# Attention and two gated layers on one core: x turned one step later, the first mask made before the first low part of the queries

## Chip, core and metric

One of the eight cores of a Trainium2 chip runs the whole program. The metric is the device time of one execution in microseconds (us), lower is better; a kernel's time is the median of its timed runs.

## What is computed

Attention over 2 x 8 heads of 768 x 64 with sinks and a window, then a spatially gated layer, then a token and channel mixing layer; all matrices are float32. Cut to its lines:

```python
# attention: n_sink = 4 and window = 128 come as input values
scores = np.matmul(q, k.transpose(0, 1, 3, 2)) / np.sqrt(D)
keep = (pos[None, :] < n_sink) | ((rel >= 0) & (rel < window))      # rel = row - column
a = softmax(np.where(keep, scores, -1e9));  x = a @ v               # heads side by side: (2, 768, 512)
# gated layer
h = relu(x @ w_in);  u, v = h[..., :512], h[..., 512:]
x = (u * (w_spatial @ normalise(v) + b_spatial[:, None])) @ w_out
# mixing layer
u = x + (relu(x^T @ w_tok1) @ w_tok2)^T
out = u + relu(u @ w_ch1) @ w_ch2
```

## The kernel before

Each engine runs a list of its own; semaphores tie the lists together. The attention stage goes by numbered steps n, one head of one tile of 128 rows in each: step n scores head n (tile t = n // 8, 12 tiles, 96 heads), and the work that follows on it comes a fixed number of steps later. A float32 product is made of rounded high parts and low remainders, so keys, queries, weights and x are split: ACT makes high parts (k_high, q_high, weight_high, x_high), POOL the low parts of keys and weights, DVE those of queries (q_first for the two halves of the first four heads, q_low after that) and of x (x_low).

In a step PE scores the head into one of two score banks; DVE adds the mask and takes the least (mask_scores, L830); ACT takes exponentials (exps, L649). Each odd step PE turns a pair of heads' probabilities by transposes into one of two turn banks (turn_pair, L1052); even pairs are copied to p_t by ACT (L665), odd ones by DVE (pair_out, L838). Behind an odd pair the sink columns of its group are turned too (turn_sinks, L1060), for tiles that are not the first or second of a batch. Four steps after the odd pair `values` multiplies with v (L1088, and L1098 for sinks), and DVE's x_out divides by the sums into x_nat. When both halves of a tile's x are there, PE turns it in four transposes (turn_x, L1068), ACT makes x_hi of it (x_high, L680) and DVE x_lo (x_low, L857), and the tile is ready for the first layer.

Into the steps from 16 on are dealt "first units", the matmuls of x with w_in (L1013 to L1015): v units of a tile, 512 wide, and u units of three tiles, 384 wide, each in four quarters. The table WINDOWS gives the units of every eight steps; v of tile t begins at step 8 (t + 2). With one unit in a window a quarter falls on every second step (the odd ones), with two on each, with three on odd steps two, one of them behind the turned pair.

Turns take the two banks in the order of the list TURNS, and each waits until the turn two places before it has been copied out:

```python
def wait_turn_bank(n):
    kind, m = TURNS[n - 2]
    if kind == "pair" and m % 2 == 0: pe.wait_ge(pt_act, m // 2 + 1)
    if kind == "pair" and m % 2 == 1: pe.wait_ge(pt_dve, m // 2 + 1)
    if kind == "sink": pe.wait_ge(pt_sink, sink_n[m] + 1)
    if kind == "x": pe.wait_ge(x_lo_ready, m + 1)
```

At the start SP and ACT issue the first loads; the first four heads' keys and queries come in halves of two heads (s_first_k, s_first_q, then s_k[0], s_q[0]). The mask of the first tile is made by DVE in first_mask from indices that POOL lays out and the two parameters (par_i), in four instructions (L794, L795, L797, and L783 which writes the mask); L807 to L809 (later_keeps, step 3) make what ACT turns into the masks of later tiles. After the parameters, before those four, DVE makes q_first(0). When the attention stage ends, the other layers follow on PE unit by unit, and the weights' loads wait for PE's progress.

Of the kernel before, what the change touches and what calls it, by code (L numbers as in the profile page):

```python
# [23 lines left out]
B, H, S, D = 2, 8, 768, 64  # L24
# [24 lines left out]
VALUE_LAG = 4  # L49
# [9 lines left out]
def turn_step(m):  # L59
    return 2 * m + 1 + TURN_LAG  # L60


def value_step(m):
    return 2 * (m | 1) + 1 + VALUE_LAG


def x_turn_step(t):
    return H * t + H - 1 + VALUE_LAG + 2


GENERAL_STEP = H
# [129 lines left out]
def build(nc, qT, kT, kS, vL, vS_in, w_in, w_sp, b_sp, w_out, w_t1, w_t2, w_c1, w_c2, rel, key, params,  # L201
          gqT, gkT, gvL, outT):
    with ExitStack() as ctx:
        def sem(name):
            return ctx.enter_context(nc.semaphore(name))
# [4 lines left out]
        def at(name, col, shape, dt=F32):  # L210
            return nc.alloc_sbuf_tensor_at(name, [P] + shape, dt, offset=base + 4 * col)
# [6 lines left out]
        q_raw = at("q_raw", A_Q_RAW, [2, 512])  # L218
# [79 lines left out]
        s_first_k, s_first_q = sem("first_keys_loaded"), sem("first_queries_loaded")  # L298
# [6 lines left out]
        scored, masked_ready, exped = sem("scored"), sem("masked_ready"), sem("exped")  # L305
# [91 lines left out]
        def load_flag(eng):  # L397
            eng.wait_ge(s_general, 1)
            return eng.value_load(general[0:1, 0:1], min_val=0, max_val=1)
# [8 lines left out]
        def _(sp):  # L408
# [47 lines left out]
                        replace_x((g - 3) // 2)  # L456

            sp.dma_start(k_raw[:, 0, 0:256], kT[0, :, 0:256]).then_inc(s_first_k, 16)
            sp.dma_start(k_raw[:, 0, 256:512], kT[0, :, 256:512]).then_inc(s_k[0], 16)
            sp.dma_start(q_raw[:, 0, 256:512], qT[0, :, 256:512]).then_inc(s_q[0], 16)  # L460
            load_qk(1)
# [57 lines left out]
        def _(pool):  # L519
# [22 lines left out]
            def sinks_prepare(b):  # L542
                pool.wait_ge(s_ks, 16 * (b + 1))
                if b:
                    pool.wait_ge(scored, b * NT * H)
                pool.tensor_scalar(k_hi[:, :, P:P + SINKS], ks_raw[:, :, :], 1.0, 1.0, ALU.mult, ALU.mult).then_inc(ks_high_done, 1)
                pool.wait_ge(ks_high_done, b + 1)
                pool.tensor_tensor(k_lo[:, :, P:P + SINKS], ks_raw[:, :, :], k_hi[:, :, P:P + SINKS], ALU.subtract)\
                    .then_inc(ks_ready, 1)
# [49 lines left out]
        def _(act):  # L599
# [104 lines left out]
                    ins.then_inc(g_pt_ready, 1)  # L704

            act.dma_start(par_i[:, :], params).then_inc(s_par, 16)
            act.dma_start(q_raw[:, 0, 0:256], qT[0, :, 0:256]).then_inc(s_first_q, 16)
            for half in range(2):
                k_first(half)
                q_first(half)  # L710
# [63 lines left out]
        def _(dve):  # L774
            steps = [0]

            def done(ins):
                steps[0] += 1
                ins.then_inc(s_mask, 1)
                dve.wait_ge(s_mask, steps[0])  # L780

            def to_mask(at_, keep, w):
                return dve.tensor_scalar(masks[:, at_:at_ + w], keep[:, 0:w], -MASKED, MASKED, ALU.mult, ALU.add)  # L783

            def first_mask():
                dve.wait_ge(s_const, 2)
                done(dve.tensor_scalar(diag_keep, rel_sb, 0.0, None, ALU.is_ge))
                dve.wait_ge(s_par, 16)
                dve.tensor_copy(par_f[:, 0:4:2], par_i[:, 0:4:2])
                done(dve.tensor_copy(par_f[:, 1:4:2], par_i[:, 1:4:2].bitcast(I32)))  # L790
                done(dve.scalar_tensor_tensor(out=par, in0=par_f[:, 1:4:2], scalar=4294967296.0, in1=par_f[:, 0:4:2],
                                              op0=ALU.mult, op1=ALU.add))
                q_first(0)
                dve.tensor_scalar(sink_keep, key_sb, par[:, 0:1], None, ALU.is_lt)  # L794
                done(dve.scalar_tensor_tensor(out=diag_keep, in0=rel_sb, scalar=par[:, 1:2], in1=diag_keep,  # L795
                                              op0=ALU.is_lt, op1=ALU.mult))
                done(dve.tensor_tensor(first_keep, diag_keep, sink_keep, ALU.max))  # L797
                done(to_mask(MASK_FIRST, first_keep, P))
# [12 lines left out]
            def q_first(half):  # L811
                cols = slice(256 * half, 256 * half + 256)
                dve.wait_ge(q_high_done, half + 1)
                dve.scalar_tensor_tensor(out=q_st[D:P, 0, cols], in0=q_raw[D:P, 0, cols], scalar=-float(D) ** -0.5,
                                         in1=q_st[D:P, 0, cols], op0=ALU.mult, op1=ALU.subtract).then_inc(q_ready, 1)
# [38 lines left out]
            def x_low(t):  # L854
                part, i = divmod(t, 3)
                dve.wait_ge(x_hi_ready, t + 1)
                dve.tensor_tensor(x_lo[part % 2][:, :, P * i:P * i + P],  # L857
                                  tr_bank[turn_index[("x", t)] % 2][:, :].rearrange("p (k c) -> p k c", c=P),
                                  x_hi[part % 2][:, :, P * i:P * i + P], ALU.subtract).then_inc(x_lo_ready, 1)
# [10 lines left out]
            def normalise(t):  # L870
                a = t % 2
                dve.wait_ge(rstd_out, t + 1)
                dve.tensor_scalar(v_sb[:, a, :], v_sb[:, a, :], mv[:, 2 * a:2 * a + 1], rstd[:, a:a + 1],
                                  ALU.subtract, ALU.mult).then_inc(normed, 1)
# [36 lines left out]

            dve.memset(ones[:, :].bitcast(F32), 1.0).then_inc(s_ones, 1)
            first_mask()
            q_first(1)
            for n in range(N_STEP + 4):
                if n == GENERAL_STEP:
                    with dve.If(load_flag(dve) == 1):
                        dve.wait_ge(g_const, 32)
                        dve.memset(tile_at, 0.0).then_inc(g_zero, 1)
                        dve.memset(minus_at, 0.0).then_inc(g_zero, 1)  # L920
                        dve.wait_ge(g_zero, 2)
                        with dve.Fori(0, HEADS * NT) as t:
                            general_tile(t)
                if n < N_HEAD:
                    mask_scores(n)
                for m in range(1, N_PAIR, 2):
                    if turn_step(m) == n:
                        pair_out(m)
                for g in range(N_GROUP):
                    if value_step(2 * g + 1) == n - 1:  # L930
                        x_out(g)
                for t in range(TILES):
                    if x_turn_step(t) == n - 1:
                        x_low(t)
                if n == 1:
                    q_low(1)
                if n % 4 == 2 and 2 <= n // 4 + 1 < N_GROUP:
                    q_low(n // 4 + 1)
                if n == 3:
                    later_keeps()  # L940
                if n == 5:
                    general_flag()
                for t in range(TILES):
                    if MOMENTS_AT[t] == n:
                        moments(t)
                    if NORMAL_AT[t] == n:
                        normalise(t)
# [389 lines left out]
```

## Time and profile before

| what | us |
|---|---|
| median of three runs | 500.52 (499.12 to 501.57) |
| the profiled execution | 500.64 |
| its span, first to last instruction | 498.8 |
| PE busy, of the span | 482.5 (97%) |
| DVE, ACT, POOL busy | 210.0, 176.2, 156.4 |

The page gives each engine's busy time, what ended its idle time ("releaser"), and the chain of work that ended last. PE carries 93% of that chain, so time is to be found where PE stands idle: 498.8 - 482.5 = 16.3 us, nearly all before 170 us, since from 200 to 400 us PE is busy throughout. Ends of matmuls are modelled, so PE's start-to-start times are firmer than its busy times.

### The profile page before, as it was taken

To read this page: it belongs to the slowest core of one execution; us is meant where nothing else is said; L and a number is where in the kernel's file an instruction comes from. 1 tells how busy PE (TensorE), PEld (TensorE's weight loads), DVE (VectorE), ACT (ScalarE), POOL (GpSimd) and SP (SyncE) were. 2 spreads that over 40 slices of the span, in tenths; PEclk is the share of its full clock that TensorE was granted. 3 is DMA by queue.
4 is the path that set the end of the run, shared out by engine and by line. 5 is a ranking of instruction groups with operands and counts; after the bars stand their busy time and mean duration, and the time that the engine had idled before them with its cause. 6 is when DMAs were issued, how large, how long until landed. Compare 5 with 4: busy or idle time off the path is not lost.

```text
span 498.8 us, 7945 instructions
## 1 busy us (share of the span) xinstructions
PE 482.5 (97%) x3054; PEld 414.5 (83%) x3054; DVE 210.0 (42%) x530; ACT 176.2 (35%) x367; POOL 156.4 (31%) x164
## 2 busy tenths in 40 slices
PE   5899999999999999999999999999999999999997
PEld 4777878888887999998888998888888888888885
DVE  6777776876675317653221332131131121311312
ACT  5888775776674331212441231001100100100110
POOL 4544552642342579505005069950000000000000
PEclk8699999999999999999999999999999999999999
DMA  6755324433201333201002023410020000200002
GB/s 189 248 172 152 106 89 116 130 121 94 85 24 49 95 102 107 68 1 57 23 1 85 0 85 104 129 42 0 1 85 1 0 1 0 85 0 0 1 0 84
DMA packets 19624, 34.08 MB, mean 68 GB/s; under 512 B 2304, under 2 KB 5376, under 8 KB 19584
## 3 DMA queue, kind: packets, MB, share of 16 engines
q1 hardware_dynamic: 19296, 33.42, 21.6%
q8 instruction: 25, 0.41, 0.4%
q10 hardware_dynamic: 288, 0.13, 0.1%
q14 instruction: 15, 0.12, 0.1%
HBM read 30.39 MB, written 3.15 MB: 67 GB/s over the span
## 4 chain that ended last, share of the span: by engine, by line
PE 93%; DVE 3%; issue 1%; DMA 1%; ACT 1%; DVEq 0%; ACTq 0%
PE bank L1013 25%; PE bank L1015 25%; PE bank L1014 25%; PE bank L1088 5%; PE bank L1052 4%; PE bank L1028 3%; PE bank L1029 2%; PE bank L1068 1%; PE bank L1098 1%; DVE p_t L838 1%; PE bank L1255 1%; DMA q_raw<-qT 1%; DVE masked L830 1%; DVE q_st L819 0%; ACT probs L649 0%
## 5 line engine op out<-in xcount | busy, mean ns | idle before, releaser
L1002 DVE SCALAR_TENSOR_TENSOR hch_lo<-bank,hch_hi 128x512 fp32r<-128x512 f32 x36 | 24.9, 691 | 153.8 <-ACT hch_hi L771 153.8
L771 ACT ACTIVATE hch_hi<-bank 128x512 fp32r<-128x512 f32 x36 | 21.5, 598 | 169.0 <-PE bank L1015 169.0
L649 ACT ACTIVATE probs<-masked,small 128x288 f32<-128x288 f32 (+1 forms) x96 | 48.9, 511 | 32.4 <-DVE small L830 30.8
L1015 PE MATMUL bank<-up_hi,wc_lo 128*128 128x512 f32 x144 | 56.0, 389 | 0.0
L1014 PE MATMUL bank<-up_lo,wc_hi 128*128 128x512 f32 x144 | 56.0, 389 | 0.0
L1013 PE MATMUL bank<-up_hi,wc_hi 128*128 128x512 f32 x144 | 56.0, 389 | 0.0
L1014 PE MATMUL bank<-hch_lo,wc_hi 128*128 128x512 f32 x144 | 56.0, 389 | 0.0
L1015 PE MATMUL bank<-hch_hi,wc_lo 128*128 128x512 f32 x144 | 56.0, 389 | 0.0
L1013 PE MATMUL bank<-hch_hi,wc_hi 128*128 128x512 f32 x144 | 56.0, 389 | 0.0
L830 DVE CUSTOM_DVE_ANT_0 masked<-bank,masks 128x288 f32<-128x288 f32 (+1 forms) x96 | 40.8, 426 | 26.4 <-PE bank L1029 24.0
L540 POOL TENSOR_TENSOR k_lo<-k_raw,k_hi 128x512 fp32r<-128x512 f32 x23 | 29.7, 1289 | 67.0 <-ACT k_hi L606 67.0
L1028 PE MATMUL bank<-k_hi,q_st 128*128 128x288 f32 (+1 forms) x96 | 33.8, 355 | 5.4 <-DVE small L830 3.4
L1014 PE MATMUL bank<-wsp_lo,vn_hi 128*128 128x384 f32 x96 | 32.1, 334 | 0.0
L1013 PE MATMUL bank<-wsp_hi,vn_hi 128*128 128x384 f32 x96 | 32.1, 334 | 0.0
L1015 PE MATMUL bank<-wsp_hi,vn_lo 128*128 128x384 f32 x96 | 32.1, 334 | 0.0
L1014 PEld LDWEIGHTS bank<-hch_lo,wc_hi 128*128 128x128 f32 x144 | 27.0, 188 | 5.7
L1013 PEld LDWEIGHTS bank<-up_hi,wc_hi 128*128 128x128 f32 x144 | 27.1, 188 | 5.6
L1014 PEld LDWEIGHTS bank<-up_lo,wc_hi 128*128 128x128 f32 x144 | 27.0, 188 | 5.6
L1013 PEld LDWEIGHTS bank<-hch_hi,wc_hi 128*128 128x128 f32 x144 | 27.0, 188 | 5.6
L1015 PEld LDWEIGHTS bank<-up_hi,wc_lo 128*128 128x128 f32 x144 | 27.0, 188 | 5.5
L1015 PEld LDWEIGHTS bank<-hch_hi,wc_lo 128*128 128x128 f32 x144 | 27.0, 188 | 5.5
L557 POOL TENSOR_TENSOR wc_lo<-stage,wc_hi 128x512 fp32r<-128x512 f32 x24 | 30.9, 1288 | 2.0
(128 smaller groups left out, 1018.2 us busy)
## 6 DMA issues: line engine op xcount, KB each, us to landing
stage<-w_c SPq DMA_DIRECT2D x24, 256.0 KB, 2.7
k_raw<-kT SPq DMA_DIRECT2D x23, 256.0 KB, 2.9
q_raw<-qT SPq DMA_DIRECT2D x23, 256.0 KB, 3.0
v_sl<-vL SPq DMA_DIRECT2D x12, 264.0 KB, 3.1
outT<-out_sb SPq DMA_DIRECT2D x11, 256.0 KB, 2.1
stage<-w_sp SPq DMA_DIRECT2D x12, 192.0 KB, 2.8
stage<-w_in SPq DMA_DIRECT2D x8, 256.0 KB, 3.9
stage<-w_out SPq DMA_DIRECT2D x4, 256.0 KB, 3.2
```

Of the source, the lines that this page charges most:

```text
L540: pool.tensor_tensor(k_lo[:, hs, c0:c0 + P], raw, k_hi[:, hs, c0:c0 + P], ALU.subtract).then_inc(k_ready, 1)
L557: pool.tensor_tensor(lo, staged(n), hi, ALU.subtract).then_inc(w_lo_ready, 1)
L649: act.activation(probs[:, n % N_PROB, 0:w], masked[:, n % N_MASKED, 0:w], ACT.Exp, bias=least[:, n % 8:n % 8 + 1], scale=-1.0).then_inc(ex ...
L771: act.activation(hch_hi[:, u[2] % N_HCH, :], bank[:, :], ACT.Relu).then_inc(hi_ready, 1)
L830: dve.tensor_tensor_reduce(masked[:, n % N_MASKED, 0:w], score_bank[n % 2][:, 0:w], masks[:, m:m + w], 1.0, 3e38, ALU.add, ALU.min, least[ ...
L1002: dve.scalar_tensor_tensor(out=hch_lo[:, f % N_HCH, :], in0=bank[:, :], scalar=0.0, in1=hch_hi[:, f % N_HCH, :], op0=ALU.max, op1=ALU.subt ...
L1013: pe.matmul(out, a_hi, b_hi, start=first, stop=False, skip_group_check=skip)
L1014: pe.matmul(out, a_hi, b_lo, start=False, stop=False, skip_group_check=skip)
L1015: return pe.matmul(out, a_lo, b_hi, start=False, stop=last, skip_group_check=skip)
L1028: pe.matmul(score_bank[n % 2][:, 0:w], q, k_hi[:, h, 0:w], start=True, stop=False)
L1052: ins = pe.transpose(tr_bank[n % 2][:, at_:at_ + P], probs[:, head % N_PROB, c:c + P], ident[:, :])
L1088: ins = pe.matmul(bank[rows, DV * place:DV * place + DV], p_t[:, m % N_PT, own], v_sl[:, slot, DV * h:DV * h + DV], start=m % 2 == 0 and a ...
```

## The change

x_turn_step is one larger, so x of tile t is turned in step 8 t + 14, which is even and turns no pair, in place of 8 t + 13. The split of x on ACT and DVE goes along, one step later each. The order of the list TURNS, and so the banks, stay as they were.

At the start the first half of the first queries is loaded from SP's queue, second, in place of ACT's, second there. DVE makes q_first(0) behind the whole first mask, and q_first(1) behind the masking of head 0, in place of before it. POOL's split of the first sink keys waits until two heads are masked.

```diff
 def x_turn_step(t):
-    return H * t + H - 1 + VALUE_LAG + 2
+    return H * t + H - 1 + VALUE_LAG + 3
...
             sp.dma_start(k_raw[:, 0, 0:256], kT[0, :, 0:256]).then_inc(s_first_k, 16)
+            sp.dma_start(q_raw[:, 0, 0:256], qT[0, :, 0:256]).then_inc(s_first_q, 16)
...
                 if b:
                     pool.wait_ge(scored, b * NT * H)
+                else:
+                    pool.wait_ge(masked_ready, 2)
...
             act.dma_start(par_i[:, :], params).then_inc(s_par, 16)
-            act.dma_start(q_raw[:, 0, 0:256], qT[0, :, 0:256]).then_inc(s_first_q, 16)
...
-                q_first(0)
                 dve.tensor_scalar(sink_keep, key_sb, par[:, 0:1], None, ALU.is_lt)
...
             first_mask()
-            q_first(1)
+            q_first(0)
...
                         x_low(t)
+                if n == 0:
+                    q_first(1)
                 if n == 1:
                     q_low(1)
```

PE around the turn of x of tile 3 (x_nat), before, from the turn of the sinks (p_cat) on; the lines L1028 and L1029 score a head, L1013 to L1015 are a quarter of a first unit:

```order
L1060 MATMUL bank<-ident,p_cat 128x128 [waits sink_columns_gathered,pt_by_scalar]
L1068 MATMUL bank<-ident,x_nat 128x128 [waits x_settled,x_natural_ready,pt_by_vector]
L1068 MATMUL bank<-ident,x_nat 128x128 x3
L1028 MATMUL bank<-k_hi,q_st 128x288 [waits masked_ready]
L1029 MATMUL bank<-k_lo,q_st 128x288
L1013 MATMUL bank<-x_hi_65,win_hi 128x384 [waits w_lo_ready]
L1014 MATMUL bank<-x_lo_67,win_hi 128x384
L1015 MATMUL bank<-x_hi_65,win_lo 128x384
```

And now, the same place (line numbers are three higher):

```order
L1063 MATMUL bank<-ident,p_cat 128x128 [waits sink_columns_gathered,pt_by_scalar]
L1031 MATMUL bank<-k_hi,q_st 128x288 [waits masked_ready]
L1032 MATMUL bank<-k_lo,q_st 128x288
L1016 MATMUL bank<-x_hi_65,win_hi 128x384 [waits w_lo_ready]
L1017 MATMUL bank<-x_lo_67,win_hi 128x384
L1018 MATMUL bank<-x_hi_65,win_lo 128x384
L1071 MATMUL bank<-ident,x_nat 128x128 [waits x_settled,x_natural_ready,pt_by_vector]
L1071 MATMUL bank<-ident,x_nat 128x128 x3
```

The turn of x, with its wait for DVE's copy (pt_by_vector), has moved behind the scores and the quarter of the next step.

DVE at the start, before, from the end of the parameters (small) to the first masking (masked); L814 is the low part of the first queries, mask_scratch and masks are the first mask:

```order
L791 SCALAR_TENSOR_TENSOR small<-small 128x2 [waits mask_step]
L814 SCALAR_TENSOR_TENSOR q_st<-q_raw,q_st 64x256 [waits q_high_done,mask_step]
L794 TENSOR_SCALAR mask_scratch<-mask_scratch,small 128x128
L795 SCALAR_TENSOR_TENSOR mask_scratch<-mask_scratch,small 128x128
L797 TENSOR_TENSOR mask_scratch<-mask_scratch 128x128 [waits mask_step]
L783 TENSOR_SCALAR masks<-mask_scratch 128x128 [waits mask_step]
L814 SCALAR_TENSOR_TENSOR q_st<-q_raw,q_st 64x256 [waits q_high_done,mask_step]
L830 ISA masked,small<-bank,masks 128x128 [waits scored]
```

And now:

```order
L793 SCALAR_TENSOR_TENSOR small<-small 128x2 [waits mask_step]
L795 TENSOR_SCALAR mask_scratch<-mask_scratch,small 128x128 [waits mask_step]
L796 SCALAR_TENSOR_TENSOR mask_scratch<-mask_scratch,small 128x128
L798 TENSOR_TENSOR mask_scratch<-mask_scratch 128x128 [waits mask_step]
L785 TENSOR_SCALAR masks<-mask_scratch 128x128 [waits mask_step]
L815 SCALAR_TENSOR_TENSOR q_st<-q_raw,q_st 64x256 [waits q_high_done,mask_step]
L831 ISA masked,small<-bank,masks 128x128 [waits scored]
L831 ISA small 128x1
L815 SCALAR_TENSOR_TENSOR q_st<-q_raw,q_st 64x256 [waits q_high_done]
```

The low part of the first half, with its wait for the queries, has moved behind the four mask instructions, and that of the second half behind the first masking.

## Rows read from the trace of the kernel before

**Rows 1.** Costliest groups: busy us, mean ns, then idle us before and its releaser.

```profile
L649 ACT ACTIVATE probs<-masked,small 128x288 f32<-128x288 f32 (+1 forms) x96 | 48.9, 511 | 32.4 <-DVE small L830 30.8
L830 DVE CUSTOM_DVE_ANT_0 masked<-bank,masks 128x288 f32<-128x288 f32 (+1 forms) x96 | 40.8, 426 | 26.4 <-PE bank L1029 24.0
```

**Rows 2.** PE's waits from 0 to 200 us: total us, times, longest us.

```profile
PE bank L1068 <- DVE p_t L838: 5.4, 8, 1.1
PE bank L1028 <- DVE small L830: 3.4, 3, 2.8
PE bank L1028 <- DVE q_st L814: 1.8, 1, 1.8
```

**Rows 3.** Timeline, PE, turns of x (tiles 0 to 3, 11): start us, us.

```profile
22.98 0.63 PE L1068 MATMUL bank<-ident,x_nat 128*128 128x128 f32 x4 [0.58 <-issue]
...
33.60 0.66 PE L1068 MATMUL bank<-ident,x_nat 128*128 128x128 f32 x4 [0.78 <-DVE p_t L838]
...
45.87 0.66 PE L1068 MATMUL bank<-ident,x_nat 128*128 128x128 f32 x4 [1.05 <-DVE p_t L838]
...
59.27 0.66 PE L1068 MATMUL bank<-ident,x_nat 128*128 128x128 f32 x4 [0.68 <-DVE p_t L838]
...
165.02 0.60 PE L1068 MATMUL bank<-ident,x_nat 128*128 128x128 f32 x4
...
167.13 0.47 PE L1013 MATMUL bank<-win_hi,x_hi 128*128 128x512 f32 x1
```

**Rows 4.** Timeline around the turn of x of tile 3, PE and DVE.

```profile
57.88 0.60 PE L1052 MATMUL bank<-ident,probs 128*128 128x128 f32 x4
...
58.32 0.27 PE L1060 MATMUL bank<-ident,p_cat 128*128 128x128 f32 x1
...
58.52 0.69 DVE L838 COPY p_t<-bank 128x512 f32<-128x512 f32 x1 [0.16 <-PE bank L1052]
...
59.68 0.38 PE L1028 MATMUL bank<-k_hi,q_st 128*128 128x288 f32 x1
...
60.02 0.34 PE L1013 MATMUL bank<-x_hi,win_hi 128*128 128x384 f32 x1
...
60.55 0.30 PE L1028 MATMUL bank<-k_hi,q_st 128*128 128x288 f32 x1
...
60.60 0.69 DVE L857 TENSOR_TENSOR x_lo<-bank,x_hi 128x512 fp32r<-128x512 f32 x1
```

**Rows 5.** Timeline of the start, DVE.

```profile
3.58 0.74 DVE L791 SCALAR_TENSOR_TENSOR small<-small 128x2 f32<-128x2 f32 x1
5.65 0.42 DVE L814 SCALAR_TENSOR_TENSOR q_st<-q_raw,q_st 64x256 fp32r<-64x256 f32 x1 [1.33 <-ACT q_st L618]
6.11 0.64 DVE L794 TENSOR_SCALAR mask_scratch<-mask_scratch,small 128x128 f32<-128x128 f32 x1
...
7.04 0.29 DVE L797 TENSOR_TENSOR mask_scratch<-mask_scratch 128x128 f32<-128x128 f32 x1
7.37 1.17 DVE L783 TENSOR_SCALAR masks<-mask_scratch 128x128 f32<-128x128 f32 x1
...
9.13 0.29 DVE L830 CUSTOM_DVE_ANT_0 masked<-bank,masks 128x128 f32<-128x128 f32 x1
...
9.67 0.69 DVE L819 SCALAR_TENSOR_TENSOR q_st<-q_raw,q_st 64x512 fp32r<-64x512 f32 x1
...
10.92 0.28 DVE L807 TENSOR_SCALAR mask_scratch<-mask_scratch,small 128x128 f32<-128x128 f32 x1
...
11.54 0.29 DVE L830 CUSTOM_DVE_ANT_0 masked<-bank,masks 128x128 f32<-128x128 f32 x1
```

**Rows 6.** Timeline of the start, ACT and POOL.

```profile
7.05 0.63 ACT L624 ACTIVATE q_st<-q_raw 128x512 fp32r<-128x512 f32 x1
7.07 1.38 POOL L540 TENSOR_TENSOR k_lo<-k_raw,k_hi 128x512 fp32r<-128x512 f32 x1 [0.41 <-ACT k_hi L606]
...
8.91 0.77 POOL L548 TENSOR_TENSOR k_lo<-ks_raw,k_hi 128x256 fp32r<-128x256 f32 x1
```

**Rows 7.** Stretch from 10 to 20 us: length; busy of PE, PEld, DVE, ACT, POOL; PE clock; DMA.

```profile
10.00:20.00 10.00, 9.17 (x54) 7.52 (x55) 7.28 (x33) 7.77 (x23) 3.88 (x3) 0.50 0.81 268
```

## Prediction

> **What bounds the kernel now.** Four views were read, in this order: who waited for whom, the turns of x on PE, one such turn with all engines around it, and the start. The costliest groups show that DVE's masking of scores idles mostly for PE, 24.0 us [rows 1], so in the attention stage DVE follows PE. PE's own waits in the first 200 us are few [rows 2]: 5.4 us in eight places ahead of the turn of x (L1068), all for DVE's copy of the turned probabilities (p_t, L838), and at the start 3.4 us for DVE's masking and 1.8 us for the low part of the queries. The change touches just these. What PE saves in the attention stage should reach the end, since every later load and split there is released by PE's progress (scored, valued, ready).
>
> Why the turn of x waits: it takes a turn bank, and where a sink group was turned in the same step that bank is the one which the pair before the sinks was turned into. It is free only when DVE has copied that pair, and the pair was turned an instant ago. In tile 3 the pair is turned from 57.88, the sinks from 58.32 (four turns in 0.44 us, so 0.11 each, and x could follow at 58.43), DVE copies from 58.52 for 0.69 us, and x starts at 59.27 [rows 3, 4]. The profile calls 0.68 us of that idle, counted from a modelled end; from start to start it is 59.27 - 58.43 = 0.84 us, and that is what I count, since PE's next instruction could have been issued then.
>
> **The turn of x.** One step later it stands behind the next head's scores and, from the window of step 32 on, one quarter of a first unit. Their start-to-start cost is 60.55 - 59.68 = 0.87 us, of which the scores are 60.02 - 59.68 = 0.34 [rows 4]. Nothing that they need is late: the scores wait for the mask of two heads before. So x would start at 58.43 + 0.87 = 59.30, when p_t is just copied at 59.21 and signalled by 59.27.
> - Eight waits hold 5.4 us. Tiles 1 and 2 have 0.78 and 1.05 of it [rows 3]; the other six share 3.57. Five like tile 3 (0.68 each) make 3.40, and the sixth, tile 8, where the window of three units already put a second quarter there, has 0.17. Five tiles at 0.84 give 4.2 us; tile 8 gives 0.2.
> - Steps 14, 22 and 30 (tiles 0, 1, 2) hold no quarter, so there only the scores cover: 3 x 0.34 = 1.0 us of waits of 0.58, 0.78 and 1.05 [rows 3].
> - Tiles 5 and 6 have no wait to lose. Tile 11 pays. Its turn at 165.02 is followed by three quarters, and the first matmul that needs the split x starts at 167.13, 2.11 us later [rows 3]. Now one of these quarters, 60.55 - 60.02 = 0.53 us [rows 4], stands ahead of the turn and covers nothing. As there is little slack between the third quarter and 167.13, I count the whole 0.53 as a new wait.
> Sum: 4.2 + 0.2 + 1.0 - 0.5 = 4.9 us. Bounds: if only scores cover anywhere, 8 x 0.34 + 0.2 - 0.5 = 2.4; if every wait goes, at the same 0.16 over the idle figure, 5.4 + 0.58 + 8 x 0.16 = 7.3, with nothing lost at tile 11.
> With the turn move x_high on ACT and x_low on DVE, each one step later. Behind x_high stood the high part of queries, behind x_low their low part, and behind that SP's next load of queries; these now go ahead of them, which can only help. The weight_high of steps 14, 22 and 30 comes behind x_high instead, one activation late, for a piece that PE needs six steps on.
>
> **The start.** Before, DVE waits for the queries, makes the first low part at 5.65 and only then the four mask instructions, 6.11 to 8.54; the second low part and the first masking (9.13) follow [rows 5]. Now the mask stands first. DVE is free at 3.58 + 0.74 = 4.32. The mask's two TENSOR_SCALARs took 0.64 and 1.17 us; the second ended at 8.54 just behind POOL's split of keys, 7.07 + 1.38 = 8.45 [rows 5, 6]. The same form with POOL idle took 0.28 (L807) [rows 5]. The two instructions between took 7.37 - 6.75 = 0.62. So the mask costs 0.28 + 0.62 + 0.28 = 1.2 us, done by 5.5, or by 6.0 if POOL's second half of the keys falls on it. The queries' DMA moves from ACT's queue to second place on SP's. I assume that it lands no later than before; then the low part is at 5.65 as before, the first score unchanged, and the first masking at about 6.65 instead of 9.13.
> - That lead of 2.5 us shrinks. The second low part (0.42 us) now stands between the first two maskings, to about 7.8. q_low(1) needs ACT's high part, 7.05 + 0.63 = 7.68 [rows 6], and runs 7.8 to 8.5 (0.69); before it ran from 9.67 [rows 5]: a lead of 1.9.
> - Two maskings later, as before 10.36 to 10.92, DVE reaches L807 at about 9.1, while POOL splits the sink keys until 8.91 + 0.77 = 9.68 [rows 5, 6]. If it is held as L783 was, it ends at 9.7 and the fifth masking starts 0.34 us behind (11.54 - 10.92 - 0.28): 10.1 instead of 11.54. I take 1.4 us.
> POOL's new wait (masked_ready 2, about 7.8) sits behind the key split that ends at 8.45, so it costs nothing; if the cover goes, the sink keys, later splits and score 8 wait behind it. ACT saves one DMA issue ahead of its table load; SP's later issues slip by one issue, on loads with margin. Bounds of the start: 2.5 us if the lead holds, 0.4 if the low parts are held by POOL as well or the lead meets the next loads.
> The trace shows that L797, with two SBUF inputs, took 0.29 us beside the split that started at 7.07 [rows 5, 6], so I let only TENSOR_SCALAR be held. The Trainium skill (GPSIMD Engine Reference, Specifications) says that the SBUF interfaces are shared with VectorE, and that DVE instructions with two SBUF inputs contend too. By that rule the second low part and q_low(1) would be slowed beside the keys' split, the start would give 0.4 instead of 1.4, and the sum 5.3. L783's row agrees with the two-port half of it; L797's speaks against the other half.
>
> **Sum.** The profiled execution took 500.64 us, its span is 498.8, and the 1.84 around it stays. 500.64 - 4.9 - 1.4 = 494.3; the median, 500.52, lies 0.12 lower: **494.2 us**. A measurement of this kernel can tell about 0.5% (2.5 us) from no change.
>
> **Rivals.**
> - The start gives nothing: the lead meets a load, or the clock. Between 10 and 20 us PE is granted 0.50, the lower of its two levels, 1.2 GHz, while busy 9.17 of 10 us [rows 7]; if it rises at the same moment as before, the lead is spent at half pace. Then 500.5 - 4.9 = 495.6, and with the turn of x at its low bound 500.5 - 2.4 = 498.1. For it: the stretch is nearly full of PE work; against: it hangs on when the level rises.
> - The clock stays up, since PE now idles less between the first scores and the next. At most the stretch shrinks to ACT's 7.77 of 10 us [rows 7], so 2.2 us: 492.0. The trace does not show how little idling would do. The Trainium skill (TensorE: Matmul & The Clock Gate, What's actually happening) has activity release the throttle; by that rule the time would be this 492.0, if the scores are activity enough, and no run here shows that yet.
> - No change: DVE or ACT takes over as the bound, and PE waits elsewhere for what it saved, 500 us. Against it stands DVE's 24.0 us of waiting for PE [rows 1].
> - **Slower:** x is split too late for the first unit that needs it, two steps on. Turn to end of x_low took 60.60 + 0.69 - 59.27 = 2.02 us [rows 3, 4]. Now one exponential (0.511) and one masking (0.426) [rows 1] may stand ahead of its two steps: up to 2.96. Sure cover is the turn 0.41, scores and quarter 0.87, a pair's turn 0.44 and scores 0.34: 2.06; the value matmuls between come on top. If they hid nothing, 11 tiles would wait 0.9 each, 9.9 us, less 6.3 gained: 504.1. It decides from 0.57 us a tile.
>
> **Chances.** Forecast 0.60; start without gain 0.17; clock up 0.08; no change 0.10; slower 0.05. The first three are faster by over 0.5% but for 0.02 at the edge: faster 0.83, same 0.12, slower 0.05. The range takes the bounds of both terms: 2.4 + 0.4 = 2.8 saved gives 497.7; above, I stop at 9 us, 491.5, which takes in the clock's 492.0. Lower lies only the case that every bound (7.3 + 2.5) comes true.
>
> **What would show it.** Right: PE's wait ahead of the turn of x falls from 5.4 us to under 2, with 0.4 to 0.7 left at tiles 1 and 2; tile 11's first unit starts behind a gap of about 0.6 us; the first masking is near 6.7 and the fifth near 10.1; the stage behind 180 us is the same length, only earlier. Wrong: new waits of the first units' matmuls for x_low, first queries landing behind 5.2 us, a mask instruction held by POOL past 6 us, or a rise of the clock that comes later against the work.

## The result, and the profile after

The changed kernel took **495.01 us** (median of 6 runs, 494.49 to 495.75), the kernel before 500.02 us beside it (6 runs, 499.12 to 501.57): a ratio of 0.9891, with a 95% interval from 0.9877 to 0.9906. That is faster by 1.1%, and 494.2 was forecast. The profiled execution of the changed kernel took 495.5 us, with a span of 493.7 us: 5.1 less than the 498.8 before, while the forecast had 6.3 for the profiled execution.

First PE's waits from 0 to 200 us, after: total us, times, longest us. They answer to [rows 2].

```profile
PE bank L1031 <- DVE q_st L815: 3.1, 2, 2.1
...
PE bank L1071 <- DVE p_t L839: 1.1, 2, 0.6
PE bank L1031 <- DVE small L831: 0.7, 2, 0.4
PE bank L1016 <- DVE x_lo L858: 0.5, 1, 0.5
```

The wait of the turn of x (now L1071) fell from 5.4 us in eight places to 1.1 in two, and a new wait of 0.5 us for the split x is there. The waits at the start changed their kind and shrank: 3.4 + 1.8 = 5.2 us before, most of it for the masking, 3.1 + 0.7 = 3.8 now, most of it for the low part of the queries (L815).

PE's turns of x in tiles 1, 2, 3 and 11, and the first matmul that needs the split x of tile 11, after; the timeline gives start us, us and the idle time before. They answer to [rows 3].

```profile
33.04 0.66 PE L1071 MATMUL bank<-ident,x_nat 128*128 128x128 f32 x4 [0.50 <-DVE p_t L839]
...
44.88 0.66 PE L1071 MATMUL bank<-ident,x_nat 128*128 128x128 f32 x4 [0.60 <-DVE p_t L839]
...
57.99 0.66 PE L1071 MATMUL bank<-ident,x_nat 128*128 128x128 f32 x4
...
159.91 0.60 PE L1071 MATMUL bank<-ident,x_nat 128*128 128x128 f32 x4
...
162.01 0.47 PE L1016 MATMUL bank<-win_hi,x_hi 128*128 128x512 f32 x1 [0.45 <-DVE x_lo L858]
```

Tiles 1 and 2 still wait, 0.50 and 0.60 us, tile 3 no longer, and the gap of tile 11 has come.

To see where the lead arose, the start of each head's scores on PE is set against the same head of before. The lead, in us:

| scores of head | lead | what lies between |
|---|---|---|
| 8 | 0.54 | the start |
| 16 | 0.57 | turn of tile 0: 0.03 |
| 24 | 0.82 | tile 1: 0.25 |
| 32 | 1.25 | tile 2: 0.43 |
| 40, 48 | 2.06, 2.85 | tiles 3 and 4: 0.81, 0.79 |
| 64 | 2.86 | tiles 5 and 6: 0.01 |
| 72 | 3.67 | tile 7: 0.81 |
| 80 | 4.05 | tile 8: 0.38 |
| 88 | 4.84 | tile 9: 0.79 |
| first quarter behind head 95 | 5.63 | tile 10: 0.79 |
| first matmul on x of tile 11 | 5.12 | tile 11: -0.51 |

5.12 us is the difference of the spans, 5.1. Behind it nothing changes: the same 310 us of unit work, from 180 us after and from 185 us before, show PE busy for 310.00 us in both, with the same 1474 instructions. The columns are length, then busy of PE, PEld, DVE, ACT, POOL, the granted clock and the DMA; the first row is of after, the second of before.

```profile
180.00:490.00 310.00, 310.00 (x1474) 267.30 (x1472) 87.74 (x137) 53.67 (x97) 70.48 (x72) 1.00 0.12 36
```

```profile
185.00:495.00 310.00, 310.00 (x1474) 267.33 (x1473) 87.26 (x137) 54.18 (x98) 71.13 (x72) 1.00 0.12 36
```

So the turn of x gave 4.6 us (5.12 less the 0.54 that stand at head 8) and the start 0.5 in this execution, against 4.9 and 1.4 in the sum. Now the start, after: DVE, then POOL, and one row of ACT. They answer to [rows 5, 6].

```profile
5.00 0.69 DVE L798 TENSOR_TENSOR mask_scratch<-mask_scratch 128x128 f32<-128x128 f32 x1
5.73 0.23 DVE L785 TENSOR_SCALAR masks<-mask_scratch 128x128 f32<-128x128 f32 x1
5.99 0.42 DVE L815 SCALAR_TENSOR_TENSOR q_st<-q_raw,q_st 64x256 fp32r<-64x256 f32 x1
7.21 0.29 DVE L831 CUSTOM_DVE_ANT_0 masked<-bank,masks 128x128 f32<-128x128 f32 x1 [0.80 <-PE bank L1032]
...
7.54 0.99 DVE L815 SCALAR_TENSOR_TENSOR q_st<-q_raw,q_st 64x256 fp32r<-64x256 f32 x1
...
8.89 0.69 DVE L820 SCALAR_TENSOR_TENSOR q_st<-q_raw,q_st 64x512 fp32r<-64x512 f32 x1
...
10.04 0.71 DVE L808 TENSOR_SCALAR mask_scratch<-mask_scratch,small 128x128 f32<-128x128 f32 x1
...
10.99 0.28 DVE L831 CUSTOM_DVE_ANT_0 masked<-bank,masks 128x128 f32<-128x128 f32 x1
```

```profile
4.74 0.81 POOL L533 TENSOR_TENSOR k_lo<-k_raw,k_hi 128x256 fp32r<-128x256 f32 x1 [0.37 <-ACT k_hi L614]
6.97 1.27 POOL L541 TENSOR_TENSOR k_lo<-k_raw,k_hi 128x512 fp32r<-128x512 f32 x1 [1.43 <-ACT k_hi L609]
9.04 0.81 POOL L549 TENSOR_SCALAR k_hi<-ks_raw 128x256 fp32r<-128x256 f32 x1 [0.79 <-DVE small L831]
9.93 0.73 POOL L551 TENSOR_TENSOR k_lo<-ks_raw,k_hi 128x256 fp32r<-128x256 f32 x1
```

```profile
3.88 0.42 ACT L621 ACTIVATE q_st<-q_raw 128x256 fp32r<-128x256 f32 x1 [0.33 <-DMA q_raw<-qT]
```

The mask is made by 5.96 us and the first masking is at 7.21 instead of 9.13. But L798 and the second L815, both with two inputs in SBUF, took 0.69 and 0.99 us where 0.29 and 0.42 were counted: both began while POOL was at work (4.74 to 5.55, 6.97 to 8.24). POOL then waited 0.79 us in its new wait, so that its split of the sink keys fell on L808. The fifth masking (10.99) leads by 0.55 us, 11.54 - 10.99.

### The profile page after: what moved, and what is told of

Its sections match the earlier page's. It is cut to its first block, busy times and chain, and to the rows that moved or that the text cites. A ratio compares the mean times of both kernels' runs of the same rounds, so it can differ in the third digit from the quotient of the medians.

```text
span 493.7 us, 7945 instructions
## 1 busy us (share of the span) xinstructions
PE 483.2 (98%) x3054; PEld 415.5 (84%) x3054; DVE 208.7 (42%) x530; ACT 177.2 (36%) x367; POOL 158.9 (32%) x164
## 4 chain that ended last, share of the span: by engine, by line
PE 94%; DVE 3%; ACT 1%; issue 1%; DMA 1%; DVEq 0%
PE bank L1016 26%; PE bank L1017 25%; PE bank L1018 25%; PE bank L1091 5%; PE bank L1055 4%; PE bank L1031 3%; PE bank L1032 2%; PE bank L1101 1%; PE bank L1071 1%; PE bank L1258 1%; DVE masked L831 1%; DMA par_i<-params 1%; PE bank L1063 0%; DVE q_st L815 0%; DVE x_lo L858 0%
## 5 line engine op out<-in xcount | busy, mean ns | idle before, releaser
L1031 PE MATMUL bank<-k_hi,q_st 128*128 128x288 f32 (+1 forms) x96 | 35.1, 367 | 3.9 <-DVE q_st L815 3.1
```

Of the source, the lines that this page charges most:

```text
L1031: pe.matmul(score_bank[n % 2][:, 0:w], q, k_hi[:, h, 0:w], start=True, stop=False)
```

## The experiments

Medians are given with the kernel before in the same session (500.4 to 500.9 us; beside the changed kernel it took 500.02). The ratio is of runs set beside each other and can differ by some tenths of a us from that of the two medians. Since parts of a us are at stake, the rows of the traces are read beside the times. The first diff is against the kernel before, the others against the changed kernel, and the last against the kernel with the quarters on even steps.

**The turn of x alone.**

```diff
-    return H * t + H - 1 + VALUE_LAG + 2
+    return H * t + H - 1 + VALUE_LAG + 3
```

> The kernel before with x turned one step later and nothing else changed. Theory (the two parts are independent, and the turn of x carries most): the waits ahead of the turn of x fall from 5.4 us to about 1.1, tile 11 gets a wait of 0.45, the lead over the kernel before is near 0 at head 16 and grows by 0.8 at each of tiles 3, 4, 7, 9, 10, 0.4 at tile 8 and 0.2 to 0.4 at tiles 1 and 2; 5.0 - 0.5 = 4.5 us, so 495.5. Rival (the start opens room that the turn needs): under 3 us, 497 or more.

Measured: 495.9 us against 500.91, ratio 0.99 (0.9885 to 0.9915). PE's waits for p_t are 1.3 us, the wait for x_lo 0.5. From head 24 to head 95 the lead grows from -0.11 to 4.56 us, 4.67 (5.71 - 0.82 = 4.89 in the changed kernel, at the same heads). So the turn is nearly all of the gain. The start is the old one, and yet it lost 0.37 us by head 16 against the profiled execution of before. DVE and POOL there:

```profile
6.77 1.24 DVE L797 TENSOR_TENSOR mask_scratch<-mask_scratch 128x128 f32<-128x128 f32 x1
...
8.39 0.98 DVE L814 SCALAR_TENSOR_TENSOR q_st<-q_raw,q_st 64x256 fp32r<-64x256 f32 x1
```

```profile
6.48 1.38 POOL L540 TENSOR_TENSOR k_lo<-k_raw,k_hi 128x512 fp32r<-128x512 f32 x1
...
8.36 0.72 POOL L548 TENSOR_TENSOR k_lo<-ks_raw,k_hi 128x256 fp32r<-128x256 f32 x1
```

The same L797 that took 0.29 us in [rows 5] took 1.24 here, since POOL's split had begun 0.29 us ahead of it; in [rows 5, 6] DVE began at 7.04 and POOL at 7.07. Which of the two comes first decides.

**The start alone** (the changed kernel, x turned in the old step).

```diff
-    return H * t + H - 1 + VALUE_LAG + 3
+    return H * t + H - 1 + VALUE_LAG + 2
```

> The changed kernel with x turned in its old step. Theory (low parts with two SBUF inputs are held by POOL as well, so most of the lead is lost): fifth masking near 11.0 us, head 8 scored 0.5 us earlier than before, waits ahead of the turn of x still 5.4 us, 499.5. The forecast's value of 1.4 us would give 498.6 and the fifth masking near 10.1.

Measured: 499.54 us against 500.91, ratio 0.9977 (0.9967 to 0.9987), so 1.15 us less (0.65 to 1.65; the medians differ by 1.37). The time is the theory's 499.5, but the kernel before was 0.9 us slower here than beside the changed kernel, so only the difference counts, and its interval holds the forecast's 1.4 and not the theory's 0.5. The waits for p_t are as before, 5.2 us in eight places. This time DVE came first at the second low part (7.25, POOL 7.41) and was held at the third:

```profile
7.25 0.42 DVE L815 SCALAR_TENSOR_TENSOR q_st<-q_raw,q_st 64x256 fp32r<-64x256 f32 x1
...
8.04 1.32 DVE L820 SCALAR_TENSOR_TENSOR q_st<-q_raw,q_st 64x512 fp32r<-64x512 f32 x1
```

```profile
7.41 1.41 POOL L541 TENSOR_TENSOR k_lo<-k_raw,k_hi 128x512 fp32r<-128x512 f32 x1 [1.90 <-ACT k_hi L609]
```

POOL's split took 1.41 us instead of 1.27 where DVE was ahead of it. The lead is 0.77 us at head 8, 0.93 at head 32 and 0.99 from head 40 to the end. The start is thus worth about 1 us, of which the place where DVE and POOL meet moves some tenths. By the spans the two parts add: 498.8 - 494.9 = 3.9 us for the turn, 498.8 - 497.8 = 1.0 for the start, against 5.1 for both.

**Without POOL's new wait.**

```diff
-                else:
-                    pool.wait_ge(masked_ready, 2)
```

> The changed kernel without POOL's new wait for two maskings ahead of the first sink keys. Theory A (the wait only shifts the split into L808): the split runs from about 8.25 to 9.6 us, L808 takes 0.28 in place of 0.71, the fifth masking comes 0.3 to 0.4 earlier, 494.6. Theory B (the split then holds the low part of the second group, as the split of keys held that of the second half): that low part takes 1.0 or more in place of 0.69, and the fifth masking and the time stay: 495.0.

Measured: 495.01 us, ratio 0.9891 (0.9875 to 0.9908). The fifth masking is 0.8 us earlier, 10.17, and L808's counterpart is free of POOL:

```profile
7.48 0.46 DVE L813 SCALAR_TENSOR_TENSOR q_st<-q_raw,q_st 64x256 fp32r<-64x256 f32 x1
...
9.46 0.28 DVE L806 TENSOR_SCALAR mask_scratch<-mask_scratch,small 128x128 f32<-128x128 f32 x1
...
10.17 0.29 DVE L829 CUSTOM_DVE_ANT_0 masked<-bank,masks 128x128 f32<-128x128 f32 x1
```

```profile
6.39 1.27 POOL L541 TENSOR_TENSOR k_lo<-k_raw,k_hi 128x512 fp32r<-128x512 f32 x1 [0.91 <-ACT k_hi L607]
```

Most of the 0.8 us is not the wait's: POOL's split of the keys began at 6.39 instead of 6.97 here, so that the second low part took 0.46 instead of 0.99, and the second masking came at 7.97 instead of 8.56. From the second masking to the fifth it took 2.20 us instead of 2.43, so about 0.2 of lead is the wait's, of the 0.43 that DVE's L808 had lost by it (0.71 - 0.28). The ratio is the changed kernel's, so no time shows it; theory A's 0.4 us lies inside the interval and isn't ruled out. Theory B's hold did not come: the low part of the second group took 0.69.

**Tile 11's x turned in the old step.**

```diff
-    return H * t + H - 1 + VALUE_LAG + 3
+    return H * t + H - 1 + VALUE_LAG + (2 if t == TILES - 1 else 3)
```

> The changed kernel with x of the last tile turned in its old step. Theory (the quarter that moved ahead of the last turn is worth 0.5 us): the first matmul of the last v unit no longer waits 0.45 us for x_low, 494.5. Rival (the wait is made up later by the weights' splits that follow): no change, 495.0.

Measured: 494.35 us, ratio 0.9881 (0.9863 to 0.9898). PE's wait for x_lo is gone from its list, and the first matmul on tile 11's x follows the quarter before it at once (160.65 behind 160.37). 0.5 was expected, and 0.7 is the difference of the medians of two sessions. The trace bears out the 0.5: from head 95 to the end the lead falls by 0.08 us (6.57 to 6.49), by 0.60 in the changed kernel (5.71 to 5.11). It shows another thing too. Up to step 100 this program is the changed kernel's, and yet its lead is 0.99 us at head 8 and grows to 1.92 by head 16 (0.54 and 0.57 there); between these heads PE came to full pace much earlier than there:

```profile
15.95 0.61 PE L1031 MATMUL bank<-k_hi,q_st 128*128 128x288 f32 x1
...
17.07 0.40 PE L1031 MATMUL bank<-k_hi,q_st 128*128 128x288 f32 x1 [0.30 <-DVE small L831]
```

In the changed kernel the scores were still at half pace at 22.06 us, and at full pace at 23.27 (the last rows of this document).

**The first queries on ACT's queue again.**

```diff
-            sp.dma_start(q_raw[:, 0, 0:256], qT[0, :, 0:256]).then_inc(s_first_q, 16)
...
+            act.dma_start(q_raw[:, 0, 0:256], qT[0, :, 0:256]).then_inc(s_first_q, 16)
```

> The changed kernel with the first half of the first queries loaded from ACT's queue again, as before the change. Theory: ACT's high part starts at about 5.1 us instead of 3.88, ends at about 5.65, still ahead of DVE's 5.99, when the mask is done; so the queue of this load is worth nothing, 495.0 us, and the first masking stays near 7.2. Rival: the queries' place in the queues sets the start, because SP's second half of keys then lands earlier or ACT's table load later: the first masking moves by over 0.5 us, 494.4 or 495.6.

Measured: 494.83 us, ratio 0.9881 (0.9866 to 0.9896). ACT's high part began at 4.80, later than 3.88 and still ahead of the mask, and the first masking came at 6.80 instead of 7.21, because this time the mask was not held. The queries came later, and with them ACT's second high part of the keys and POOL's split of it, which began at 5.60, when L798 was done. The place in the queue is worth nothing that can be measured.

**POOL's second group behind the second low part.**

```diff
+                if g == 1:
+                    pool.wait_ge(q_ready, 2)
```

> The changed kernel, but POOL starts the split of the second group of keys only when the second low part of the queries is made. Theory: that low part took 0.99 us only because POOL's split ran beside it; it then takes 0.42 to 0.45, the second masking starts about 0.5 us earlier (8.0 instead of 8.56), and POOL's split starts about 1 us later, at about 8.0, where it holds the next two-input operation, the third low part (0.69), instead. If the hold only changes places, the fifth masking stays near 11.0 and the time is 495.0; if it lands in DVE's idle time, the fifth masking comes at about 10.5 and the time is 494.5. Rival, that two SBUF inputs are not what POOL holds: the low part still takes 0.99 with POOL idle.

Measured: 495.33 us, ratio 0.9891 (0.9875 to 0.9906). DVE's second and third low part, and POOL's split:

```profile
7.07 0.42 DVE L817 SCALAR_TENSOR_TENSOR q_st<-q_raw,q_st 64x256 fp32r<-64x256 f32 x1
...
8.18 1.28 DVE L822 SCALAR_TENSOR_TENSOR q_st<-q_raw,q_st 64x512 fp32r<-64x512 f32 x1 [0.36 <-ACT q_st L629]
```

```profile
7.64 1.28 POOL L543 TENSOR_TENSOR k_lo<-k_raw,k_hi 128x512 fp32r<-128x512 f32 x1 [1.11 <-ACT k_hi L611]
```

With POOL out of the way the second low part takes 0.42, and the hold has moved to the third, 1.28 instead of 0.69; the fifth masking is at 10.87. As expected, it only changes places. The test is weaker than meant: these keys landed late here (POOL was released by ACT's high part), so that the wait hardly acted.

**Ten dummy matmuls instead of six ahead of the first scores.**

```diff
-N_IDLE = 6
+N_IDLE = 10
```

> The changed kernel with ten instead of six dummy matmuls ahead of the first scores, about 0.49 us each (six took 2.93), so that PE is busy until about 6.4 us, when the first scores could start at 6.51. Theory: the first scores went at half pace (0.41 to 0.45 us, against 0.27 to 0.30 in the kernel before) because PE stood idle for 2.13 us before them, and the stretch to 23.0 us runs at half pace for the same reason; with PE kept busy the first score takes 0.30 us, and if the pace holds, the stretch from 10 to 20 us shrinks from PE's 9.05 busy us to what DVE and ACT need, about 7.8: up to 2.2 us gained, 492.8 us. Rival: the later pauses of the start (0.98 us ahead of the third head) bring the pace down all the same; then only the first four scores gain, up to 4 x 0.14 = 0.6 us, most of it in DVE's shadow, and the time is 494.6 to 495.0. Second rival: the dummies end late and push the first scores; 495.5.

Measured: 495.24 us, ratio 0.9894 (0.9879 to 0.9909). The first scores take 0.30 us (0.45 in the changed kernel); but from 8 to 10 us PE is busy only 0.94 us and the clock row (the last but two) reads 0.54, and head 4 takes 0.44:

```profile
8.00:10.00 2.00, 0.94 (x4) 0.39 (x3) 1.54 (x4) 0.98 (x3) 1.94 (x2) 0.54 0.76 257
```

```profile
6.14 0.30 PE L1031 MATMUL bank<-k_hi,q_st 128*128 128x128 f32 x1 [0.60 <-issue]
...
10.15 0.44 PE L1031 MATMUL bank<-k_hi,q_st 128*128 128x128 f32 x1 [0.64 <-DVE small L831]
```

The first rival holds: behind the later pauses the pace is down, and nothing is gained.

**The quarters on even steps** (with tile 11 as above), so that the turns of x of tiles 1 and 2 have a quarter ahead of them too.

```diff
-    return done + 4 * len(WINDOWS.get(step // 8, ())) * (step % 8 + 1) // 8
+    return done + (4 * len(WINDOWS.get(step // 8, ())) * (step % 8 + 1) + 4) // 8
```

> The changed kernel with two things mended that its trace shows: tile 11's x is turned in the old step (nothing covers it one step later), and the quarters of the windows with one unit are put on the even steps, so that the turns of x of tiles 1 and 2 have a quarter ahead of them as well. Theory: the two waits of PE for the turned probabilities (1.1 us) and the wait for the split x (0.5) are gone from PE's list, each as lead that stays to the end: 495.0 - 1.1 - 0.5 = 493.4 us. Rival: the quarters only change the place of the wait (the scores that now follow without a quarter wait for the masking), and 494.4 remains, as with tile 11 alone.

Measured: **492.72 us** (492.36 to 493.28, 5 runs), ratio 0.9842 (0.9829 to 0.9856), better than both kernels, and 0.7 below the expectation. The start's scatter has a part in it (a lead of 1.05 us at head 16, 0.57 in the changed kernel), and so has the way of counting: from head 16 to head 32 the lead grew by 2.26 us, by 0.68 in the changed kernel, so tiles 1 and 2 gave 1.6 us more from start to start, where the profile's idle figures had made 1.1. No wait for p_t is left, and 0.2 us of one for x_lo; the turns of tiles 1 and 2:

```profile
32.65 0.63 PE L1071 MATMUL bank<-ident,x_nat 128*128 128x128 f32 x4
...
43.52 0.66 PE L1071 MATMUL bank<-ident,x_nat 128*128 128x128 f32 x4
```

**Dummies in the later pauses as well** (with the quarters on even steps and ten dummies first; the first kernel of the two with 1, 1, 2 dummies at the three places, the second with 2, 2, 4).

```diff
+                for _ in range({2: 2, 4: 4}.get(n, 0)):
+                    keep_busy()
                 if n < N_HEAD:
                     score(n)
+                for _ in range({3: 2}.get(n, 0)):
+                    keep_busy()
```

> The kernel with the quarters on even steps and tile 11 as before (492.7 us), plus dummy matmuls of 512 columns in PE's pauses of the start: ten ahead of the first scores, one ahead of head 2, one behind head 3, two ahead of head 4 (the four that were added ahead of the first scores took 4.09 - 2.93 = 1.16 us, 0.29 each, so these cover about half of the pauses of 0.62, 0.58 and 0.64 us that were left). Theory: the pace falls because PE stands idle in these pauses, and if they are half filled it stays up, or falls later: the 128x288 scores behind head 8 take 0.38 us and less instead of 0.61, the stretch from 10 to 20 us loses up to 2.2 us, 490.5 us. Rival: half filled is as bad as empty; the pace falls near 9 us, the turns of probabilities behind it take 0.65 for two, and the time stays 492.7.

> As the one with dummies in the pauses, but twice as many: two ahead of head 2, two behind head 3, four ahead of head 4, which at 0.29 us each fill the pauses (0.58, 0.58, 1.16 against 0.62, 0.58 and 1.05 between the turns and head 4). Theory: PE is busy from 1.45 us on, the pace never falls, DVE and ACT set the rate up to 20 us, and the time is 490.5 us (492.7 less up to 2.2). Rival: the stretch to 23 us is set by DVE, ACT and POOL even at full pace, so the pace is worth nothing there and the time stays 492.7. Third: the pauses from 13 to 17 us bring the pace down later; then a part of the 2.2 us is gained, 491.6. Where the dummies push head 4, up to 0.5 us is lost.

Measured: 493.5 us (ratio 0.9872, 0.9846 to 0.9899) and 493.23 us (0.9865, 0.9837 to 0.9893), no faster than the 492.72 without them. The second went at full pace from 8.6 to 14 us, and yet head 8 comes later. The stretch from 12 to 14 us (columns as above) of the second, and of the kernel with the quarters on even steps:

```profile
12.00:14.00 2.00, 1.18 (x21) 0.87 (x19) 1.30 (x8) 2.00 (x7) 1.05 (x1) 1.00 0.93 315
```

```profile
12.00:14.00 2.00, 1.70 (x19) 1.19 (x18) 1.52 (x6) 2.00 (x5) 1.27 (x1) 1.00 0.84 257
```

Head 8 on PE's timeline, in the same two:

```profile
15.08 0.58 PE L1031 MATMUL bank<-k_hi,q_st 128*128 128x288 f32 x1 [0.91 <-DVE q_st L820]
```

```profile
14.65 0.58 PE L1031 MATMUL bank<-k_hi,q_st 128*128 128x288 f32 x1 [0.38 <-DVE small L831]
```

At full pace PE is busy 1.18 us of these 2, at half pace 1.70, and ACT, the fourth busy number, 2.00 in both. The record of the clock reads 1.00 in both rows; that the second is at half pace shows in its turns of one head (0.43 and 0.48 us, 0.30 and 0.33 in the first), and in the kernel with the start alone the same 1.70 us stand beside a recorded 0.50. ACT sets the rate there; what PE does faster, it waits longer for (0.91 instead of 0.38 us ahead of head 8). From 15 us on PE was at half pace again (0.58), after waits of 0.82 and 0.91 us, so these two kernels do not show what full pace would give from 15 to 22 us. Two other traces do: with tile 11's x in the old step PE was at full pace from 17.07 us on, with the queries on ACT's queue from 19.94, and in each the lead grew by 0.93 us from head 8 to head 16, the turn of tile 0 included, by 0.03 in the changed kernel.

The dummies also tell whether the pause ahead of the first scores made these slow. The ten of the kernel with ten alone, and those of the second kernel here with its first score:

```profile
1.45 4.09 PE L1160 MATMUL bank<-ones 128*128 128x512 f32 x10 [1.45 <-DVE ones L913]
```

```profile
1.45 4.64 PE L1160 MATMUL bank<-ones 128*128 128x512 f32 x10 [1.45 <-DVE ones L913]
6.08 0.45 PE L1031 MATMUL bank<-k_hi,q_st 128*128 128x128 f32 x1
```

Here the first score took 0.45 us with no pause ahead of it. The dummies ahead of the first score go at half pace themselves, 0.43 us from start to start in every trace; only in the kernel with ten alone did the last of them reach 0.23. So the theory that the pause of 2.13 us had brought the pace down is not borne out: no matmul of the changed kernel went at full pace before 22 us.

## Why the prediction was right, and where its terms were off

**The turn of x** was right in mechanism and nearly so in size: 4.9 counted, 4.6 found.
- Tiles 3, 4, 7, 9 and 10: 0.79 to 0.81 us each, counted as 0.84. Counting from start to start rather than by the profile's idle figure of 0.68 [rows 3] was worth the trouble, though 0.03 to 0.05 too much.
- Tiles 1 and 2: 0.25 and 0.43 for 0.34 each, and 0.50 and 0.60 of their waits left, as foretold (0.4 to 0.7).
- **Tile 0 failed**: 0.03 for 0.34. In the profiled execution after, its turn at 22.69 still went at half pace (0.82 us for the four turns, 0.66 at tile 1), and full pace came with the scores at 23.27; before, it came at 21.66. The lead of that tile went into that. The step had priced the scores at the pace of tile 3. How much the tile gives is in part luck: the moment of the rise scatters between executions, from 17.07 us with tile 11's x in the old step to past 23.3 with the first of the two kernels with dummies in the pauses, whose lead shrank by 0.36 us from head 8 to head 16.
- Tile 8: 0.38 for 0.2. Tile 11: -0.51 for -0.5, and the experiment that undoes it gives it back.
- x_low of tile 3 ended 2.17 us behind its turn (57.99 to 60.16, from the two rows below), for up to 2.96 allowed and 2.02 before; no tile but 11 waited for it. The slower rival had nothing to stand on.

DVE's split of x, tiles 3 and 11, after:

```profile
59.47 0.69 DVE L858 TENSOR_TENSOR x_lo<-bank,x_hi 128x512 fp32r<-128x512 f32 x1
...
161.18 0.69 DVE L858 TENSOR_TENSOR x_lo<-bank,x_hi 128x512 fp32r<-128x512 f32 x1 [2.54 <-ACT x_hi L683]
```

**The start** was the term that was mis-sized by the traces: 1.4 counted; the four kernels with this same start lead by 0.54, 0.77, 0.81 and 0.99 us at head 8. By the time of the start alone it is 1.15 (0.65 to 1.65), which does not exclude 1.4. All lie within its bounds of 0.4 to 2.5. Two of its steps failed, and a third point mattered less than it seemed.
- "So I let only TENSOR_SCALAR be held." L798 (0.69), the second L815 (0.99), L797 in the kernel with the turn alone (1.24) and the third low part with the start alone (1.32) show that DVE's operations with two SBUF inputs are held as well, if POOL began first. L797 in [rows 5] had begun 0.03 us ahead of POOL; it was read as an operation that is not held, and showed one that came first. The trace of before had a held one as well, the second low part, beside POOL's first operation on the sink keys (the two rows below): it took 0.53 us for 0.42 and ended 0.27 behind it. The Trainium skill (GPSIMD Engine Reference, Specifications) has just this, contention with DVE instructions with two SBUF inputs; the traces here agree, and the sum by its rule, 5.3, is nearer to the 5.1 of the spans than 6.3. The 0.4 that this sum had for the start is too little by the time of the start alone.
- "It costs nothing", of POOL's new wait: the second masking came at 8.56 instead of 7.8, since the second low part had been held, and POOL waited 0.79 us. The cover went by the first step's failure.
- The queries landed at 3.88 instead of the 5.14 of before, and it was worth nothing, as the kernel with the old queue shows: the mask ends last. The assumption that they land no later was safe, not needed.

The second low part before, and POOL beside it:

```profile
8.57 0.53 DVE L814 SCALAR_TENSOR_TENSOR q_st<-q_raw,q_st 64x256 fp32r<-64x256 f32 x1
```

```profile
8.43 0.40 POOL L546 TENSOR_SCALAR k_hi<-ks_raw 128x256 fp32r<-128x256 f32 x1
```

The first masking came at 7.21 for 6.65: the mask was done at 5.96, which is the forecast's 6.0 for the case that POOL falls on it, so that the low part began at 5.99 for 5.65; and the first scores went at half pace, which put 0.80 us between the low part and the masking where the start alone had 0.55. Of the signs that were named, the first masking near 6.7 and the fifth near 10.1 did not come (7.21 and 10.99), and one of the wrong ones did, a rise of the clock that comes later against the work.

**The clock.** The rival that it stays up did not come true in the changed kernel: PE was at half pace from its first dummies to the scores at 22.06. Its price of 2.2 us was not reached either: ACT is full from 12 to 14 us in the traces compared above, and full pace up to 14 us brought nothing, while 0.9 of lead went with full pace from 17 or 20 us on. The Trainium skill (TensorE: Matmul & The Clock Gate, What's actually happening) has activity release the throttle. The runs neither bear that out nor refute it: in the kernel with ten dummies the pace rose while they ran, which would agree; but in the changed kernel PE was busy for 9.05 us of the 10 from 10 to 20 us and stayed at half pace. The first scores do not tell either: 0.45 us behind pauses of 2.13 and of none, 0.30 behind 0.60, 2.10 (the start alone) and 1.80 (before) [rows 2]. The 492.0 by it did not come, and what decides when the level rises and falls stays open.

**The sum.** By the spans, 6.3 us were forecast and 5.1 came: the start missed 0.9, tile 0 0.3 and the five full tiles 0.2, and tile 8 gave 0.2 more. By the medians, 494.2 was forecast and 495.0 came; as the kernel before took 500.02 beside it and not 500.52, that is 5.0 us for the 6.3 forecast. The misses lie inside the bounds that were drawn for the two terms.

## What to carry to other kernels

Where an engine waits for a copy that was started an instant ago, put work of its own between that is due anyway, and price the gain start to start; look then for the places where no such work exists (tiles 1 and 2) or where the moved work is itself awaited (tile 11), since these two together were worth 2.3 us more here (495.0 to 492.7, of which 2.1 show in the traces behind head 16). Before moving work on DVE, set its rows against POOL's by which began first: an operation that was not held because it came first by 0.03 us proves nothing. Before pricing an engine's pace, look for another engine that is busy for the whole of the same stretch. And a start like this one scatters by up to a us from one execution to the next, by the landing of loads and by the moment at which PE comes to full pace; one trace does not size a change of some tenths there.

## What the runs showed of the hardware

- DVE and POOL hold each other in both directions: a DVE operation that began second ended 0.1 to 0.5 us behind POOL's (L798 at 5.69 behind 5.55, L815 at 8.53 behind 8.24, the third low part at 9.36 behind 8.82 with the start alone): in these rows its undisturbed time of 0.29, 0.42 and 0.69, less 0.13 to 0.15. And POOL's split of 128x512 took 1.41 instead of 1.27 us where DVE began first. The masking of scores, which reads a PSUM bank, was not held: 0.29 us at 9.61 beside POOL's split, as at 8.56 with POOL idle (changed kernel).
- The granted clock in the record can miss a pace. In the changed kernel it reads 1.00 everywhere, while the scores go at half pace up to about 23 us:

```profile
6.51 0.45 PE L1031 MATMUL bank<-k_hi,q_st 128*128 128x128 f32 x1 [2.13 <-DVE q_st L815]
...
22.06 0.59 PE L1031 MATMUL bank<-k_hi,q_st 128*128 128x288 f32 x1
...
22.69 0.82 PE L1071 MATMUL bank<-ident,x_nat 128*128 128x128 f32 x4
23.27 0.38 PE L1031 MATMUL bank<-k_hi,q_st 128*128 128x288 f32 x1
```

The same 128x288 scores (L1031) take 0.44 to 0.61 us up to 22.06 and at most 0.41 from 23.27 on. Seven of the twelve traces read 1.00 throughout, and in all seven PE went at half pace from its first matmul until 17 us or later; in the other five some of the first scores were at full pace, and the record shows 0.50 behind them. The pace is to be read from the durations of equal matmuls, and the row of the clock only with them.
